# Attention on VectorE: one instruction for a row's shift and scale, one pair for a head's reciprocals

### Which function is being tuned?

```python
q_bucket = np.sum((np.einsum('bhsd,dk->bhsk', q, proj) > 0) * powers, axis=-1)   # k_bucket the same way
mask = q_bucket[:, :, :, None] == k_bucket[:, :, None, :]
scores = scale * np.matmul(q, k.transpose(0, 1, 3, 2))
scores = np.where(mask, scores, -1000000000.0)
scores = scores - np.max(scores, axis=-1, keepdims=True)
attn = np.exp(scores)
attn = attn / (np.sum(attn, axis=-1, keepdims=True) + 1e-09)
x = np.matmul(attn, v)            # 2 x 8 heads, 768 rows of 64, all float32
# then 1536 tokens of 512: a top-1 mixture of 8 experts, and a gated two-layer MLP
```

### What was edited?

Scale and bias of a tile become two neighbouring columns of one array SB, and the negated maximum goes into the second column of a pair in NM whose first column holds 1.0 from the start. One instruction computes (maximum < MISS/2) times (1.0, maximum). The reciprocals of all six tiles of a head are taken at step t = 2 of the next head; before, three were taken at t = 2 and three at t = 5. The last tile and the exponential's operands follow suit.

```diff
-        nmx = AR[:, (o := take(12)):o + 12]
-        scl = AR[:, (o := take(12)):o + 12]
-        nbs = AR[:, (o := take(12)):o + 12]
+        NM, SB = (carve(AR, take(24), [12, 2]) for _ in range(2))
...
-                        act.activation(PR[te % 2].rearrange("p (b k) -> p b k", b=2), SP[te % 2][:, :, 0:HALF], ACT.Exp, bias=nbs[:, c:c + 1],
-                                       scale=scl[:, c:c + 1], accum_out=rsum[:, c:c + 1]).then_inc(probs, 1)
+                        act.activation(PR[te % 2].rearrange("p (b k) -> p b k", b=2), SP[te % 2][:, :, 0:HALF], ACT.Exp, bias=SB[:, c, 1:2],
+                                       scale=SB[:, c, 0:1], accum_out=rsum[:, c:c + 1]).then_inc(probs, 1)
...
             dve.memset(PTH[0][:, 0:2, :].bitcast(f32), 0.0).then_inc(spare_zero, 1)
             dve.memset(FR[:, 0:4 * P].bitcast(f32), 0.0).then_inc(setup, 1)
+            dve.memset(NM.rearrange("p t c -> p (t c)"), 1.0).then_inc(spare_zero, 1)
...
                         dve.wait_ge(maxed, tau)
-                        dve.tensor_scalar(scl[:, c:c + 1], nmx[:, c:c + 1], MISS / 2, None, ALU.is_lt)
-                        dve.tensor_scalar(nbs[:, c:c + 1], nmx[:, c:c + 1], MISS / 2, nmx[:, c:c + 1], ALU.is_lt, ALU.mult).then_inc(shifts, 1)
+                        dve.scalar_tensor_tensor(out=SB[:, c, :], in0=NM[:, c, 1:2].to_broadcast([P, 2]), scalar=MISS / 2, in1=NM[:, c, :],
+                                                 op0=ALU.is_lt, op1=ALU.mult).then_inc(shifts, 1)
...
-                    c = (1 - u) * NQ + g * GT
-                    dve.tensor_scalar(rden[:, g * GT:(g + 1) * GT], rsum[:, c:c + GT], 1e-9, None, ALU.add).then_inc(recs, 1)
-                    dve.wait_ge(recs, 2 * n + 1)
-                    dve.reciprocal(rrec[:, g * GT:(g + 1) * GT], rden[:, g * GT:(g + 1) * GT]).then_inc(recs, 1)
+                    c = (1 - u) * NQ
+                    dve.wait_ge(probs, NQ * h)
+                    dve.tensor_scalar(rden, rsum[:, c:c + NQ], 1e-9, None, ALU.add).then_inc(recs, 1)
+                    dve.wait_ge(recs, 2 * h - 1)
+                    dve.reciprocal(rrec, rden).then_inc(recs, 1)
...
-                    dve.wait_ge(recs, 2 * n + 2)
+                    dve.wait_ge(recs, 2 * h)
                     dve.wait_ge(fin, n + 1)
...
                 if t == 5:
                     shift()
                     low_parts()
-                    reciprocals()
                     scaled_group()
                     maximum()
 
+            dve.wait_ge(spare_zero, 2)
```

More of the change, by code:

```diff
@@ L733, in _ @@
                 c = (tile // NQ % 2) * NQ + tile % NQ
-                act.activation(PR[tile % 2].rearrange("p (b k) -> p b k", b=2), SP[tile % 2][:, :, 0:HALF], ACT.Exp, bias=nbs[:, c:c + 1],
-                               scale=scl[:, c:c + 1], accum_out=rsum[:, c:c + 1]).then_inc(probs, 1)
+                act.activation(PR[tile % 2].rearrange("p (b k) -> p b k", b=2), SP[tile % 2][:, :, 0:HALF], ACT.Exp, bias=SB[:, c, 1:2],
+                               scale=SB[:, c, 0:1], accum_out=rsum[:, c:c + 1]).then_inc(probs, 1)
             for n in range(2):
@@ L1024, in maximum @@
                         dve.wait_ge(scores, tau + 1)
-                        dve.tensor_reduce(out=nmx[:, c:c + 1], in_=SP[t % 2][:, :, 0:HALF], axis=AX.XY, op=ALU.max, negate=True).then_inc(maxed, 1)
+                        dve.tensor_reduce(out=NM[:, c, 1:2], in_=SP[t % 2][:, :, 0:HALF], axis=AX.XY, op=ALU.max, negate=True).then_inc(maxed, 1)
                 def next_bits():
@@ L1092, in _ @@
                                       PTH[1][:, 3 * b:3 * b + 3, cols].bitcast(f32), ALU.subtract).then_inc(end_lo, 1)
-            n = 4 * (NH - 1)
+            n = 2 * (NH - 1)
             dve.wait_ge(probs, TAU_END)
```

### What did one profiled run look like?

How to read it: one execution, slowest core, us unless ns; L and a number is a source line. 1 busy time by engine, 2 the same in 40 slices (tenths; PEclk the granted TensorE clock), 3 DMA queues, 4 the chain that set the end, 5 groups by cost and what they waited for, 6 DMA issues and landing times.

```text
span 778.1 us, 13696 instructions
## 1 busy us (share of the span) xinstructions
PE 749.8 (96%) x4312; PEld 670.6 (86%) x4312; DVE 530.9 (68%) x1091; ACT 443.0 (57%) x884; POOL 170.3 (22%) x223
## 2 busy tenths in 40 slices
PE   7999999999999898999999998999999999999995
PEld 5899999999999887899999996888888888888884
DVE  6999989999999887888888885433454334643322
ACT  4787888778788664677777774324343233432310
POOL 8384434544546316100000000000010000010001
PEclk9999999999999996999999999999999999999999
DMA  4252222323221405756666664322333323342001
GB/s 127 73 187 80 70 74 76 81 68 88 71 76 43 137 11 167 249 193 210 215 206 210 213 209 146 97 96 82 115 115 125 106 82 106 115 132 81 1 1 54
DMA packets 66198, 89.27 MB, mean 115 GB/s; under 512 B 6816, under 2 KB 48736, under 8 KB 66144
## 3 DMA queue, kind: packets, MB, share of 16 engines
q1 hardware_dynamic: 62688, 79.15, 33.4%
q0 software_dynamic: 3456, 9.44, 3.6%
HBM read 74.52 MB, written 6.29 MB: 104 GB/s over the span
## 4 chain that ended last, share of the span: by engine, by line
PE 90%; DVE 6%; issue 1%; DMA 1%; ACT 1%; POOL 0%; POOLq 0%; ACTq 0%; DVEq 0%
PE PTP L1561 25%; PE SP L1561 12%; PE OT L1416 8%; PE SP L1384 8%; PE PTP L1573 7%; PE SP L1580 7%; PE PTP L1435 6%; PE PTP L1574 3%; PE SP L1581 3%; PE PRB L1338 3%; PE OT L1401 3%; PE PRB L1313 2%; DVE FR L919 2%; DVE AR L1025 1%; DVE FR L992 1%
## 5 line engine op out<-in xcount | busy, mean ns | idle before, releaser
L932 DVE TENSOR_TENSOR FR<-AR,FR 128x1024 fp32r<-128x1024 f32 (+3 forms) x191 | 180.9, 959 | 154.3 <-ACT FR L753 124.2
L1561 PE MATMUL PTP<-FR 128*128 128x512 f32 x864 | 203.1, 391 | 3.0 <-DVE FR L932 3.0
L1561 PEld LDWEIGHTS PTP<-FR 128*128 128x128 f32 x864 | 163.2, 189 | 37.3 <-issue 3.3
L753 ACT ACTIVATE FR<-AR 128x1024 fp32r<-128x1024 f32 x114 | 118.4, 1053 | 0.2 <-DMA AR<-in_moe_w_a_dram 0.2
L648 POOL DMA_INDIRECT out_dram<-AR x12 | 11.7, 975 | 447.0 <-DVE AR L1280 445.2
L1561 PE MATMUL SP<-FR 128*128 128x512 f32 x432 | 103.6, 389 | 0.0
L684 ACT ACTIVATE FR<-PTP 128x384 fp32r<-128x384 f32 x188 | 82.7, 496 | 31.7 <-PE PTP L1435 31.4
L670 ACT ACTIVATE AR<-SP,AR 128x768 f32<-128x768 f32 x95 | 95.0, 1000 | 7.2 <-DVE AR L982 5.4
L992 DVE TENSOR_TENSOR FR<-PTP,FR 128x384 fp32r<-128x384 f32 x186 | 94.6, 550 | 2.9 <-ACT FR L684 2.3
L1561 PEld LDWEIGHTS SP<-FR 128*128 128x128 f32 x432 | 81.1, 188 | 16.8
L1025 DVE TENSOR_REDUCE AR<-SP 128x1 f32<-128x768 f32 x96 | 91.3, 951 | 5.5 <-PE SP L1384 3.9
(11 more groups left out here) (150 smaller groups left out, 951.2 us busy)
## 6 DMA issues: line engine op xcount, KB each, us to landing
AR<-in_moe_w_dram SPq DMA_DIRECT2D x64, 512.0 KB, 4.3
AR<-in_moe_w_a_dram SPq DMA_DIRECT2D x18, 512.0 KB, 3.4
AR<-in_moe_w_b_dram SPq DMA_DIRECT2D x18, 512.0 KB, 3.4
AR<-in_moe_w_out_dram SPq DMA_DIRECT2D x18, 512.0 KB, 4.3
FR<-FR SPq DMA_DIRECT2D x32, 192.0 KB, 2.7
AR<-in_q_dram SPq DMA_DIRECT2D x16, 192.0 KB, 2.5
AR<-in_k_dram SPq DMA_DIRECT2D x16, 192.0 KB, 2.4
AR<-in_v_dram SPq DMA_DIRECT2D x16, 192.0 KB, 2.4
```

Source lines behind the costliest of these rows:

```text
L753: act.activation(ring(c)[0], RAW[c % NRAW], ACT.Copy).then_inc(chunk_hi, 1)
L932: return dve.tensor_tensor(out, a, b, op)
L1561: ins = pe.matmul(ps, l, r, start=first and m == 0, stop=last and m == 2)
```

### How fast was the old version?

| | |
|---|---|
| time, median of three runs | 780.58 us (780.31 to 782.07) |
| the profiled execution: its time, its span | 779.76 us, 778.1 us |
| busy in the span: PE, DVE, ACT, POOL | 749.8, 530.9, 443.0, 170.3 us |
| busy between 160 and 210 us: PE, DVE, ACT | 49.50, 45.70, 40.22 us |
| chain that ended last, by engine | PE 90%, DVE 6%, issue 1%, DMA 1%, ACT 1% |
| the steps of attention | from about 11 to 286 us |
| L981 and L982 between 60 and 330 us | x77 each, mean 149 and 204 ns |
| L1003 and L1005 between 60 and 330 us | x26 each, mean 184 and 177 ns |

### What happened to the run time?

New time over old: 1.008, so slower.

The changed kernel takes 787.42 us (median of 6 runs, 785.71 to 787.79) against 780.85 us (median of 6, 780.31 to 782.07). The ratio is 1.008, 95% interval 1.0067 to 1.0093, so it is 5.2 to 7.3 us slower. The profiled execution after took 785.71 us, the shortest of its six by 1.6 us, with a span of 784.1 us against 778.1.

The account below looks back on a forecast made before the run. TensorE was taken to bound the steps of attention, with most of the removed VectorE work off the path. First head, last head and reciprocals at t = 5 gave 780.6 - 0.5 - 0.3 - 0.3 = 779.5 us, range 777.9 to 780.9.

Parts of the forecast that it names:

- The step that failed: Shift and scale on VectorE: new instruction 0.161 us against 0.15 + 0.12 for the pair, saving about 0.11 us a tile.
- That most of VectorE's work is off the path: Attention steps: TensorE bounds them, VectorE's turns on the chain are the bucket bits, so most removed work saves no time.
- The gain in the first head: First head, where the pipeline fills and VectorE is on the chain: perhaps five tiles, 0.5 us saved.
- The gain in the last head: Last head, which VectorE's routing work delays: two or three tiles, 0.3 us saved.
- The reciprocals at t = 5: Scaling at t = 5 then waits for the closing products alone: 0.02 us a head, 0.3 us in all saved.
- The way to slower that was named: First and last heads' exponentials, last tile's shift: new form 0.2 us dearer in eight tiles, 782.2 us; chance of slower 0.05.

### Why was the prediction wrong?

**Main cause.** The new instruction for scale and bias reads two tensors from SBUF, and in this kernel such an instruction waited until GpSimd's tensor_tensor, which reads SBUF, had ended. It took about 0.16 us or less in 65 of 95 cases and 0.27 to 2.18 us in 30. With the pair of one-column instructions put back alone the kernel took 782.41 us instead of 787.42, and none of the pair took over 0.21 us. With the new form put into the kernel before, for the bias alone, it took 789.73 us instead of 780.92. The stalls that cost most in the changed kernel are the two longest, 1.70 and 2.18 us beside GpSimd's splits of weight chunks; those of 0.4 and 0.75 us in every steady head cost only 0.05 us a head there (a head's period was 17.04 us, and 16.99 with the pair put back).

**The step that failed.** The prediction priced the new instruction at 0.161 us from the nearest form in the trace, a single execution on eight columns at L1158, and took 0.11 us a tile as saved. That row is from the routing, where no GpSimd tensor_tensor ran beside it; in the attention heads GpSimd splits q, k, v and weight chunks, and between 160 and 210 us it was busy 23.05 of 50 us. The median was right (161 ns), the mean was 307 ns, and the pair had taken 0.27 us. So VectorE saved nothing by it, and the exponentials waited 14.7 us for it in all, against 5.4 us for the pair.

The Trainium skill, page "SBUF — State Buffer", section "Who interferes with whom", says that a VectorE instruction with two SBUF inputs contends with a GpSimd instruction that reads SBUF, and not with one that only writes it. The traces agree on both halves: 0.72 us beside a GpSimd tensor_tensor, 0.16 us beside a GpSimd memset.

The sign of it stood in the trace of the kernel before, in other instructions, and was not looked for. Its timeline has an addition on three columns that took 0.92 us instead of 0.16 and ended at 58.01, GpSimd's at 57.99:

```profile
56.99 1.00 POOL L536 TENSOR_TENSOR FR<-AR,FR 128x384 fp32r<-128x384 f32 x1
57.09 0.92 DVE L1003 TENSOR_SCALAR AR<-AR 128x3 f32<-128x3 f32 x1
```

Three of the 30 executions of this addition began beside a GpSimd tensor_tensor, and all three were long (0.63, 0.92 and 0.82 us). The one of 0.82 us, at 249.50, is why its mean between 60 and 330 us was 184 ns where its median is 159.

**That most of VectorE's work is off the path** was right for the steady heads of the kernel before, and of the changed kernel too: only the bucket bits are on the chain there. It was taken to hold for any change of VectorE's times, and it does not: with the new instruction but the old reciprocals, stalls of 0.4 and 0.75 us a head put nearly all of VectorE's instructions from t = 4 to the scaling at t = 5 on the chain, and the head's period rose from 16.86 to 17.25 us. That slack was less than its stalls.

**The gain in the first head** (0.5 us predicted) came nearly in full in the profiled execution, but by luck. From the first row maximum to the bucket bits of the second head the kernel before took 22.85 us, the changed kernel 22.39 and the kernel with the pair put back 22.85 again. The prediction had not reckoned with stalls, and in that stretch of the profiled execution only one execution of the instruction took over 0.17 us (0.37). With the reciprocals put back alone, and with the GpSimd memset added, the same stretch took 23.24 us, with stalls of up to 0.99 and 0.75 us in it. **The gain in the last head** (0.3 us predicted) became a loss of 1.42 us in the stretch from the last bucket bits to the last logits, which holds the stall of 2.18 us under the 2.34 us that GpSimd takes for a weight chunk. With the pair put back the loss there is 0.03 us.

**The reciprocals at t = 5** were predicted to bring 0.02 us a head, because the closing products' signal is about as late as the reciprocal. The reason fits the trace: with them gone VectorE stood idle for 0.44 us before the scaling. The gain did not come. With the merged reciprocals alone the scaling started 0.03 us later at t = 5 and 0.07 us later at t = 2, a head's period was 16.99 us against 16.86, and the time 782.41 against 780.92 us, a difference with an interval from 0 to 3.0 us. The changed semaphore waits and register instructions ahead of the scaling are the likely reason, which no run isolated. Beside the stalls the merged reciprocals did save time: with the single instruction kept and the old reciprocals put back a head took 17.25 us against 17.04, and the kernel 789.98 us against 787.42.

**The way to slower that was named**, the new form being 0.2 us dearer with its repeated column, had the right instruction, the wrong cause and the wrong place. With neither repetition nor pair it stalled as well, and it did so in every steady head and beside the weight chunks, not in eight tiles by a fixed sum. Its time, 782.2 us, was 5.2 us under the median of 787.42.

Of the 6.0 us between the two profiled spans 4.1 us arose before the last logits were scaled. The other 1.9 us came in the stages that the change does not touch, and the execution with the pair put back had them too. In those two TensorE's clock came back to 2.4 GHz after the experts' products had begun, in the kernel before just ahead of them; no run changed that alone.

### What carries over to other kernels?

Price an instruction by its form and by what GpSimd does beside it: here two small VectorE instructions that read one tensor each (0.27 us together) beat one that reads two tensors from SBUF (0.16 us alone, up to 2.18 us under a GpSimd instruction). Before merging, look for VectorE instructions whose maximum is far above their median, and compare their ends with the ends of GpSimd's: blocked time is counted as busy, so neither the busy share nor the idle columns show it. And the slack off the critical path is spent anew in each turn of the loop: here stalls of 0.4 and 0.75 us a head were absorbed but for 0.05 us where 0.35 us of other work had been taken away, and put nearly all of VectorE on the path where it had not.

### What was not expected of the hardware?

- A VectorE instruction with two tensors from SBUF, of 128 x 2 or 128 x 1 elements, that started while a GpSimd tensor_tensor ran ended 0.01 to 0.03 us after that one's end, or after its own 0.16 us where that came later, as four of 34 did in the changed kernel. A VectorE tensor_tensor with one tensor in PSUM and one in SBUF (L992) did not wait: it took 550 ns on the mean and 560 at most.
- One-column tensor_scalar instructions never stalled (at most 157 and 207 ns), but wider ones did: 0.92 us on three columns, and 2.30 us on 12 integer columns (L965 before and L964 after). A reciprocal on three or six columns did not (at most 179 and 192 ns, twice beside a GpSimd tensor_tensor in each kernel). What separates them was not tried.
- Taking about 0.35 us of VectorE's work out of the step t = 5 cost 0.13 us a head without the stalls and saved 0.21 us with them.
